# A recurrence, a router and experts on one core: dots by matmul, eight unit buffers, tables by doubling, an earlier gather and moved folds

## The edit

The loads give each unit r and k turned in one tile (rk) and k and v as rows in another (kv), in three transfers, and there are eight sets of these instead of four. The term of the current step is no longer formed from rows: GpSimd multiplies the scaled rk halves, TensorE sums them with a small matrix of u and w (uw), ScalarE copies the sums out. Scaling r and k is one VectorE instruction. The power tables are formed by doubling instead of eight scans; the first scores are issued ahead of the turned k table. The first gather reads its indices straight from ids, and the load of the first expert's w2 is issued behind it instead of ahead of it. The routing's plan is moved to other slots, its opening steps are done before the previous stage's w2 low parts, filler matmuls in the first routing are fewer, and the lo_m slices are taken earlier.

```diff
-PLAN = {1: ("count", 0), 2: ("digit", 0), 3: ("count", 1), 4: ("digit", 1), 6: ("count", 2), 7: ("digit", 2),
+PLAN = {0: ("count", 0), 1: ("digit", 0), 2: ("count", 1), 3: ("digit", 1), 5: ("count", 2), 6: ("digit", 2),
         8: ("count", 3), 9: ("digit", 3), 10: ("count", 4), 11: ("digit", 4), 13: ("count", 5), 14: ("digit", 5),
-        15: ("rows", 0), 17: ("before", 0), 22: ("tiles", 0)}
+        16: ("rows", 0), 18: ("before", 0), 22: ("tiles", 0)}
...
-        rt = [sb(f"rt{i}", [ROWS, NP, P]) for i in range(B)]
-        kt = [sb(f"kt{i}", [ROWS, NP, P]) for i in range(B)]
-        rn = [sb(f"rn{i}", [P, H, D]) for i in range(B)]
-        kn = [sb(f"kn{i}", [P, H, D]) for i in range(B)]
-        vn = [sb(f"vn{i}", [P, H, D]) for i in range(B)]
+        rk = [sb(f"rk{i}", [ROWS, 2, NP, P]) for i in range(Q)]
+        kv = [sb(f"kv{i}", [P, 2, H, D]) for i in range(Q)]
+        prod = [sb(f"prod{i}", [ROWS, NP, P]) for i in range(2)]
+        dotv = [sb(f"dotv{i}", [P, H, D]) for i in range(2)]
         att = [sb(f"att{i}", [P, 2, NP, P]) for i in range(2)]
         kturn = sb("kturn", [ROWS, NP, P])
-        rpow = sb("rpow", [ROWS, NP, P])
-        kpow = sb("kpow", [ROWS, NP, P])
+        rkpow = sb("rkpow", [ROWS, 2, NP, P])
         npow = sb("npow", [P, H, D])
-        un = sb("un", [P, H, D])
+        ut = sb("ut", [ROWS, NP])
+        uw = sb("uw", [ROWS, NP, 2])
...
+            def load(u):
+                q = u % Q
                 for par in range(2):
                     rows = slice(64 * par, 64 * par + D)
-                    sp.dma_start(rt[b][rows].rearrange("p n t -> p (n t)"), rt_d[u, par]).then_inc(s_in[b], 16)
-                    sp.dma_start(kt[b][rows].rearrange("p n t -> p (n t)"), kt_d[u, par]).then_inc(s_in[b], 16)
-                for dst, src in ((rn, rn_d), (kn, kn_d), (vn, vn_d)):
-                    sp.dma_start(dst[b][:].rearrange("p h d -> p (h d)"), src[u]).then_inc(s_in[b], 16)
+                    sp.dma_start(rk[q][rows].rearrange("p two n t -> p (two n t)"), rk_d[u, par]).then_inc(s_in[q], 16)
+                sp.dma_start(kv[q][:].rearrange("p two h d -> p (two h d)"), kv_d[u]).then_inc(s_in[q], 16)
...
+            for u in range(NU):
+                if u < Q:
+                    if u < 3:
+                        sp.wait_ge(s_gap, u + 2)
+                        sp.wait_ge(s_gapk, u + 1)
+                    else:
+                        sp.wait_ge(s_gapq, u - 2)
+                    if u >= 2:
+                        sp.wait_ge(s_in[u - 2], 48)
+                else:
+                    sp.wait_ge(s_yps, u - Q + 1)
+                    sp.wait_ge(s_stps, u - Q + 1)
+                    sp.wait_ge(s_dv, u - Q + 1)
+                load(u)
+                if u == 0:
+                    for par in range(2):
+                        sp.dma_start(ut[64 * par:64 * par + D, :], u_d[par]).then_inc(s_const, 16)
                     sp.dma_start(wg[:], wg_d.rearrange("(k p) e -> p k e", p=P)).then_inc(s_const, 16)
-            for c in range(1, NC):
-                for b in range(B):
-                    sp.wait_ge(s_y, c * B + (b - B + 1))
-                    sp.wait_ge(s_stps, c * B + (b - B + 1))
-                    load(c, b)
-                if c < NC - 1:
-                    load_shared(c - 1)
+                if u >= 2 * B and u % B == B - 1:
+                    load_shared(u // B - 2)
...
-            def products(c, b):
-                pool.wait_ge(s_in[b], (c + 1) * 112)
-                order.step(g.tensor_tensor(rn[b][:], rn[b][:], kn[b][:], ALU.mult))
-                g.tensor_tensor(kn[b][:], kn[b][:], npow[:], ALU.mult).then_inc(s_knsc, 1)
-                g.tensor_tensor(rn[b][:], rn[b][:], un[:], ALU.mult).then_inc(s_prod, 1)
-
-            def dot_v(u, b):
-                pool.wait_ge(s_dot, u + 1)
-                g.tensor_tensor(rn[b][:], vn[b][:], dot[b % 2][:].unsqueeze(2).broadcast_to([P, H, D]),
+            def products(u):
+                q = u % Q
+                pool.wait_ge(s_in[q], 48 * (u // Q + 1))
+                g.tensor_tensor(kv[q][:, 0], kv[q][:, 0], npow[:], ALU.mult).then_inc(s_knsc, 1)
+                pool.wait_ge(s_scaled, u + 1)
+                if u >= 2:
+                    pool.wait_ge(s_dot, u - 1)
+                g.tensor_tensor(prod[u % 2][:], rk[q][:, 0], rk[q][:, 1], ALU.mult).then_inc(s_prod, 1)
+
+            def dot_v(u):
+                pool.wait_ge(s_dotc, u + 1)
+                if u >= 2:
+                    pool.wait_ge(s_y, u - 1)
+                g.tensor_tensor(dotv[u % 2][:], kv[u % Q][:, 1], dot[u % 2][:].unsqueeze(2).broadcast_to([P, H, D]),
                                 ALU.mult).then_inc(s_dv, 1)
 
-            pool.wait_ge(s_const, 32)
             pool.wait_ge(s_npow, 2)
-
-            def step(c, b, first=False, last=False):
-                if not last:
-                    before = order.at
-                    products(c, b)
-                if not first:
-                    b1 = (b - 1) % B
-                    u1 = c * B + (b - 1)
-                    dot_v(u1, b1)
-
-            for b in range(B):
-                step(0, b, first=b == 0)
-            at0 = order.at
-            with pool.Fori(1, NC - 1) as c:
-                order.at = c * B + (at0 - B)
-                for b in range(B):
-                    step(c, b)
-            order.at = at0 + (NC - 2) * B
-            for b in range(B):
-                step(NC - 1, b)
-            step(NC, 0, last=True)
+            for n in range(NU + 1):
+                if n < NU:
+                    products(n)
+                if n >= 1:
+                    dot_v(n - 1)
...
-            load_weights(0, 0)
-            load_weights(0, 1)
-
             pool.wait_ge(s_logit, NU)
             pool.wait_ge(s_block, 2 * (NU - B))
             for q in range(2):
                 pool.wait_ge(s_stored[q], 16 * (NU // 2))
+            load_weights(0, 0)
+
+            def gather_first():
+                pool.sem_inc(s_seen, 1)
+                for j in range(CT):
+                    g.indirect_dma_start(out=xg[:, j, :], out_offset=None, in_=xd,
+                                         in_offset=bass.IndirectOffsetOnAxis(ap=ids[:, j:j + 1], axis=0),
+                                         bounds_check=N - 1, oob_is_err=False).then_inc(s_gath, 16)
...
-            gather(0, 1)
+            gather_first()
+            load_weights(0, 1)
...
+            def dots(u):
+                act.wait_ge(s_dot, u + 1)
+                if u >= 2:
+                    act.wait_ge(s_dv, u - 1)
+                a.copy(dot[u % 2][:], bank[:, 7, 0:E]).then_inc(s_dotc, 1)
+
+            act.wait_ge(s_zero, 1)
+            for q in range(3, Q):
+                a.copy(rk[q][:].rearrange("p two n t -> p (two n) t"),
+                       zeros[:].unsqueeze(1).broadcast_to([ROWS, 2 * NP, P])).then_inc(s_gapq, 1)
+            act.wait_ge(s_tabT, 1)
+            turned_tab = bank[:, 2, 0:NP * ROWS].rearrange("p (n r) -> p n r", r=ROWS)
+            for par in range(2):
+                a.copy(npow[:].rearrange("p (n two) d -> p n two d", two=2)[:, :, par, :],
+                       turned_tab[:, :, 64 * par:64 * par + D]).then_inc(s_npow, 1)
...
+            def scale(u):
+                q = u % Q
+                dve.wait_ge(s_in[q], 48 * (u // Q + 1))
+                v.tensor_tensor(rk[q][:], rk[q][:], rkpow[:], ALU.mult).then_inc(s_scaled, 1)
 
             dve.wait_ge(s_wt, 32)
-            order.step(v.reciprocal(powers[:, 0, :], wt[:]))
-            order.step(v.tensor_tensor(powers[:, 1, :], wt[:], wt[:], ALU.mult))
-            for k in range(2, 8):
-                order.step(v.tensor_tensor(powers[:, k, :], powers[:, k - 1, :], powers[:, k - 1, :], ALU.mult))
-            order.step(v.reciprocal(powers[:, 8, :], powers[:, 6, :]))
-            order.step(v.tensor_tensor(powers[:, 9, :], powers[:, 8, :], powers[:, 0, :], ALU.mult))
-            dve.wait_ge(s_zero, 1)
+            for k in range(7):
+                order.step(v.tensor_tensor(powers[:, k + 1, 0], powers[:, k, 0], powers[:, k, 0], ALU.mult))
+            order.step(v.reciprocal(powers[:, :, 1], powers[:, :, 0]))
+            order.inc(v.tensor_copy(rkpow[:, 0, :, 0], powers[:, 6, 1, :]))
+            order.step(v.tensor_tensor(rkpow[:, 1, :, 0], powers[:, 6, 0, :], powers[:, 0, 1, :], ALU.mult))
+            tables = rkpow[:].rearrange("p two n t -> p (two n) t")
+            for k in range(7):
+                m = 1 << k
+                order.step(v.tensor_tensor(tables[:, :, m:2 * m], tables[:, :, 0:m],
+                                           powers[:, k].rearrange("p two n -> p (two n)").unsqueeze(2)
+                                           .broadcast_to([ROWS, 2 * NP, m]), ALU.mult))
+            scale(0)
             for n in range(NP):
-                for dst, step_, start_ in ((rpow, wt[:, n:n + 1], powers[:, 9, n:n + 1]),
```

(232 more changed lines are left out.)

107 lines of the change are left out of this document (43 added, 64 removed).

## What the kernel has to compute

```python
# r, k, v: (4, 8, 768, 48); w: (8, 48) in 0.85..0.95; u: (8, 48)
for t in range(S):
    cur = einsum('bhd,bhe->bhde', u[None] * kt, vt)
    y[:, :, t] = einsum('bhd,bhde->bhe', rt, state + cur)
    state = w[None, :, :, None] * state + einsum('bhd,bhe->bhde', kt, vt)
...
# x = y as (3072, 384); 8 experts, at most cap = 384 tokens each
logits = x @ w_gate
for idx in argsort(-logits.flatten()):
    tok, e = idx // E, idx % E
    if assigned[tok] >= 0 or counts[e] >= cap:
        continue
    assigned[tok] = e
    counts[e] += 1
for e in range(E):
    mask = assigned == e
    x2[mask] = maximum(x[mask] @ w1[e], 0) @ w2[e]      # w1 384x1024, w2 1024x384
h = maximum(maximum(x2 @ m1, x2 @ m2), x2 @ m3)         # each 384x768
out = h @ m_out                                         # 768x384
```

## The kernel as it stood

| | before |
|---|---|
| median of 3 executions | 760.85 us (760.58 to 762.19) |
| the profiled execution's own time | 759.31 us |
| its span in the profile | 757.6 us |
| TensorE matmul busy | 684.9 us (90%) |
| VectorE busy | 485.8 us (64%) |
| GpSimd busy | 194.1 us (26%) |
| ScalarE busy | 191.5 us (25%) |
| hardware queue of the loads | 19168 packets, 28.53 MB |

### One profiled run, no edit

The page is one execution under the profiler, slowest core; times in us unless marked ns, Lnnn a source line. Parts: engine busy times, 40 slices in busy tenths (PEclk is TensorE's granted clock), DMA queues, the critical chain, the costliest instruction groups (busy, mean ns, idle before and its releaser), DMA issues.

```text
span 757.6 us, 16258 instructions
## 1 busy us (share of the span) xinstructions
PE 684.9 (90%) x6239; PEld 652.0 (86%) x6239; DVE 485.8 (64%) x1143; ACT 191.5 (25%) x381; POOL 194.1 (26%) x209
## 2 busy tenths in 40 slices
PE   6687877876699999999999999999999999999995
PEld 5577766766689998998899899989988999999995
DVE  7778687867766576667577665776675774254130
ACT  0122233210411431152125214311521252153111
POOL 6868767801201120122032012201220222002001
PEclk9999899975899999999999999999999999999999
DMA  8587788402301300410040014004100414000000
GB/s 207 165 267 221 207 277 251 148 22 79 120 1 57 143 32 0 166 31 31 0 187 31 10 38 160 31 0 166 31 31 0 180 38 181 29 1 31 1 1 31
DMA packets 28030, 68.28 MB, mean 90 GB/s; under 512 B 4704, under 2 KB 17888, under 8 KB 25952
## 3 DMA queue, kind: packets, MB, share of 16 engines
q1 hardware_dynamic: 19168, 28.53, 13.0%
q0 software_dynamic: 5376, 34.61, 12.3%
q10 hardware_dynamic: 3456, 4.72, 1.8%
HBM read 58.41 MB, written 9.44 MB: 90 GB/s over the span
## 4 chain that ended last, share of the span: by engine, by line
PE 70%; POOL 11%; DVE 7%; issue 6%; DMA 3%; ACT 1%; SPq 1%; POOLq 0%; DVEq 0%; ACTq 0%
PE bank L1123 22%; PE bank L1125 21%; PE bank L1124 21%; POOL rn L370 3%; POOL rn L372 3%; POOL kn L371 2%; DMA vn<-in_vn 2%; POOL rn L376 2%; PE bank L1082 2%; PE bank L1119 1%; DVE count L720 1%; PE bank L1110 1%; DVE above L706 1%; ACT hh L525 1%; PE bank L1089 1%
## 5 line engine op out<-in xcount | busy, mean ns | idle before, releaser
L409 POOL DMA_INDIRECT raw<-in_w,w_row x16 | 16.6, 1035 | 251.1 <-DVE w_row L771 180.4
L440 POOL DMA_INDIRECT out<-ot,idsc x24 | 30.5, 1273 | 187.3 <-ACT ot L551 185.1
L1123 PE MATMUL bank<-xh,w1h 128*128 128x384 f32 x192 | 67.9, 354 | 0.0
L1123 PE MATMUL bank<-hh,w2h 128*128 128x384 f32 x192 | 67.1, 350 | 0.0
L1125 PE MATMUL bank<-xh,w1l 128*128 128x384 f32 x192 | 65.3, 340 | 0.0
L1124 PE MATMUL bank<-xl,w1h 128*128 128x384 f32 x192 | 65.2, 340 | 0.0
L1125 PE MATMUL bank<-hh,w2l 128*128 128x384 f32 x192 | 64.7, 337 | 0.0
L1124 PE MATMUL bank<-hl,w2h 128*128 128x384 f32 x192 | 64.6, 336 | 0.0
L533 ACT ACTIVATE tmp_a<-bank 128x384 f32<-128x384 f32 x48 | 23.6, 492 | 149.6 <-PE bank L1125 149.6
L873 DVE TENSOR_TENSOR hl<-tmp_c,hh 128x384 fp32r<-128x384 f32 x48 | 26.8, 558 | 53.4 <-ACT hh L536 53.4
L977 PE MATMUL bank<-rt,kt 64*128 64x128 f32 x384 | 30.4, 302 | 32.4 <-DVE kt L583 28.5
(11 more groups left out here) (182 smaller groups left out, 1836.7 us busy)
## 6 DMA issues: line engine op xcount, KB each, us to landing
rt<-in_rt SPq DMA_DIRECT2D x48, 96.0 KB, 2.7
kt<-in_kt SPq DMA_DIRECT2D x48, 96.0 KB, 3.0
rn<-in_rn SPq DMA_DIRECT2D x24, 192.0 KB, 3.4
kn<-in_kn SPq DMA_DIRECT2D x24, 192.0 KB, 3.6
vn<-in_vn SPq DMA_DIRECT2D x24, 192.0 KB, 4.7
x_rows<-ysb ACTq DMA_DIRECT2D x24, 192.0 KB, 3.7
given_m<-in_m SPq DMA_DIRECT2D x3, 1152.0 KB, 7.6
given_m<-in_m_out SPq DMA_DIRECT2D x1, 1152.0 KB, 8.1
```

The costliest lines, as they stand in the source:

```text
L409: g.indirect_dma_start(out=raw[i][:], out_offset=None, in_=(w1_d, w2_d)[i], in_offset=bass.IndirectOffsetOnAxis(ap=w_row[:, 0:1], axis=0), ...
L440: g.indirect_dma_start(out=out_d, out_offset=bass.IndirectOffsetOnAxis(ap=idsc[:, j:j + 1], axis=0), in_=ot[:, j, :], in_offset=None, boun ...
L1123: pe.matmul(out, wh_, ah, start=first, stop=False)
```

## A guess before measuring

With the load stalls gone, compute was to bound the recurrence, TensorE setting the pace, and TensorE was nearly full in the experts; savings of 20 + 1 + 2 + 2 + 6 = 31 us gave 730 us, range 720 to 742 us.

## Timing with the edit

Change in run time: -4.0%.

The changed kernel takes 731.97 us in the median (729.29 to 734.04), the kernel before 761.52 us in the executions that belong to this comparison; the ratio is 0.960 (95% interval 0.9553 to 0.9647). The profiled executions have spans of 757.6 and 730.3 us, 27.3 us apart.

A forecast was written before the change was run, and what follows sets the result against it.

The forecast's parts named there:

- Step 1: Recurrence: four tiles' size instead of five, longer rows and eight sets remove nearly all DMA stalls, up to 3.80 us each.
- Step 2: Recurrence: TensorE then sets the pace at about 4.85 us a unit instead of 5.74, saving about 20 us.
- Step 3: Recurrence: TensorE gains eight small matmuls, VectorE loses its reduction, GpSimd one of four operations; no separate saving given.
- Step 4: Recurrence: tables by doubling and early scores bring about 1 us more.
- Step 5: First routing: fewer fillers ahead of the digit matmuls and lo_m slices taken out bring about 2 us.
- Step 6: After first routing: gather starts earlier, but later w2 and its low parts hold up the second slot; 2 us remain.
- Step 7: Expert stage: moved slots take some 6 us of TensorE's 10.1 us of waits for routing steps.
- The strongest counter-case: Recurrence and first expert: lower TensorE clock and late w2, 6.2 us a unit, kernel about 772 us; slower given 0.03.

## Looking back

### Why the forecast of 730 us came out, and where its terms were off

The measured 731.97 us lies beside the 730 us forecast, but that it lies so near is luck, since two errors cancel: the recurrence gave 12.5 us where 20 + 1 were expected, the experts 12.6 us where 6 were.

**The main cause** is twofold. In the recurrence it is the fifth less to load, 768 KB a unit in place of 960 KB, together with transfers that held the old kernel up. With four buffer sets and one useless transfer that restores the 960 KB, the changed kernel starts its first routing at 154.50 us, against 144.85 us with four sets alone, and takes 745.29 us against 734.53 us. Of the 9.7 us up to the routing, 2.7 are idle time of TensorE and 7.0 busy time at a mean granted clock of 0.89 in place of 0.96. From the other side, the old kernel with still lighter loads (384 KB a unit) and nothing else changed starts its first routing at 145.12 us in place of 158.08, as early as the changed kernel (145.56). In the experts it is the routing's new slots and VectorE's new order about them: put back, with the opening steps, they cost the changed kernel 15.3 us (747.27 after 731.97) and bring 18 waits of TensorE of about 0.6 us back, while the opening steps alone make 733.21 us.

**Step 1, the transfer stalls go.** Right: no wait for a load holds up TensorE any more behind the first units. But it was laid to the eight sets as much as to the bytes, and the eight sets earned nothing that could be measured: with four of them the period is 5.26 us, with eight 5.27, and the kernels take 734.53 and 731.97 us with overlapping intervals. The forecast's "up to 3.80 us" for such a stall was read from one unit; the longest wait of GpSimd for a load in the kernel before is 4.6 us.

**Step 2, the pace of 4.85 us a unit.** The undisturbed period is 4.83 us, with TensorE busy 80.00 of 85 us: the new limit was named rightly. The term of 20 us was mis-sized, because the forecast took the undisturbed pace for the mean: 12.5 us came. Over 23 periods the recurrence takes 133.06 - 11.95 = 121.1 us, 10 us more than 23 x 4.83. From 12 us to the first routing TensorE's idle time did fall by 20 us, from 33.2 to 12.9 us, but its busy time grew by 7.8 us, from 112.85 to 120.65 us, while its mean granted clock went from 0.94 to 0.91. The windows of that stretch, before and after:

```profile
12.00:158.08 146.08, 112.85 (x2487) 102.32 (x2484) 109.82 (x150) 36.11 (x101) 108.36 (x96) 0.94 0.72 214
```

```profile
12.00:145.56 133.56, 120.65 (x2796) 110.77 (x2794) 81.90 (x107) 38.75 (x124) 87.27 (x72) 0.91 0.70 199
```

The surplus lies where TensorE is granted 1.2 GHz or stands idle: the clock averages 0.60 from 12 to 28 us (1.00 in the kernel before) and one unit there takes 8.67 us; in the longest period, 10.06 us, TensorE first stands idle for 2.8 us up to 41.23 us and is then granted 0.62 and 0.53 from 42 to 46 us. The kernel before had low stretches as well, inside its 5.74 us; the forecast removed them with the stalls and priced no new ones. With the small operations that form the decay matrices (fade) moved off the time in which GpSimd works, the first of these stretches had 1.00, but 0.72 and 0.57 appeared from 40 to 46 and from 54 to 62 us, and the kernel took 731.21 us, no different. What would keep the clock up was not found.

**Step 3, the dots on TensorE.** Summing the current-step term there made one of the five tiles of a unit unnecessary, and with it the fifth of the bytes. Beyond that no gain in time is shown. The old division of work, fed with 384 KB a unit, runs at a mean of 5.10 us a unit, the new one at 5.26 to 5.27 us with its 768 KB; with 960 KB each they are at 5.74 and, with four sets, 5.56 us. VectorE's share fell from 65.40 to 49.08 of 85 us, but the work went to the engine that now sets the pace.

**Step 4, tables and early scores, 1 us.** GpSimd's first operation on a unit comes at 11.95 in place of 12.84 us: 0.9 us, right. Which of the two brought it was not tried.

**Step 5, first routing, 2 us from fewer fillers and lo_m slices taken out.** 29.81 us became 28.31 us: 1.5 us.

**Step 6, an earlier gather, 2 us after what the later load of w2 takes back.** The rows came 2.3 us sooner after their ids, and the first expert took 1.6 us longer, with a wait of 4.57 us at the second routing slot while VectorE waited for w2 and formed its low parts. The mechanism agrees with the trace; 0.7 us net remained.

**Step 7, moved slots take 6 us out of 10.1 us of TensorE's waits for routing steps.** This was too timid, and the row of waits was too small a measure: from the second expert's turned rows to the end 12.6 us went. A later expert took 69.65 us before and 67.12 us after, 2.5 us less, while its waits that the profile names sum to 2 x 0.57 + 0.63 = 1.8 us. Most of the rest is found by the distance from a count to its digit on TensorE, with the same nine matmuls between them. Before:

```profile
277.95 0.32 PE L1082 MATMUL bank<-choice,above 128*128 128x32 bf16 x6
280.53 0.18 PE L1089 MATMUL bank<-flag,digit 128*128 128x1 bf16 x1 [0.57 <-DVE flag L727]
```

and after:

```profile
261.71 0.32 PE L1092 MATMUL bank<-choice,above 128*128 128x32 bf16 x6
263.56 0.18 PE L1099 MATMUL bank<-flag,digit 128*128 128x1 bf16 x1
```

2.58 us became 1.85 us, 0.73 us for a named wait of 0.57. Three waits an expert at 0.16 us more each make some 0.5 of the missing 0.7 us (an estimate). In the windows these 0.7 us stand as busy time: TensorE is busy 67.85 us in such an expert before and 67.12 us after. Why a stop costs more than its idle time is not shown.

**The strongest counter-case**, a unit at 6.2 us through a lower clock, did not come, but it pointed at the term that fell short: 5.27 us is a third of the way there from 4.85, and its stall of the first expert by w2 came as the wait of 4.57 us. Its 772 us takes nothing off for the other terms of the sum (11 us), so it was set too high for a unit of 6.2 us.

### What to carry to other kernels

When a stage is held by its loads, ask first what each byte is for: deriving a term from tiles that are loaded anyway removed a fifth of the traffic. With four sets that was worth 10.8 us, where twice the buffers brought 2.6 us that are not clear of noise. Price a stage by its mean period with the clock that the rows grant, not by its best period, since a fuller TensorE and a changed start move the stretches of low clock. In an in-order pipeline of two engines, handle the short result that the other engine needs next ahead of the long background work: here, with the moved slots, it was worth 12.6 us where the profile named waits of 10.1 us.

### What the runs showed of the hardware

- Rows twice as long did not make the loads cheaper by the byte. By the page, the queue's packets took 13.0% of 16 x 757.6 us for 28.53 MB before, 55 us per MB, and 11.9% of 16 x 730.3 us for 23.61 MB after, 59 us per MB, with half the packets. Two other runs with the long rows come to 57 us per MB (11.2% of 16 x 745.2 us and 11.5% of 16 x 728.6 us for the same 23.61 MB), so the difference between 55 and 59 is little more than their spread.
- Loads that run far ahead delay the stores. From 12 to 50 us the DMA engines were full, and a store of a unit's rows landed after 6.7 us in the median, in place of 4.0 us in the kernel before; VectorE stood twice for it, 6.0 us in all. The Trainium skill, "DMA: Bandwidth & Descriptors", section "Queues, rings and completion order", says that an engine takes turns between its queues by whole packets; the longer landing agrees with a shared engine, though no run shows the turns themselves. The depth of the prefetch is what differs: with four sets and nothing else changed the stores landed after 3.7 us in the median in the same stretch, and VectorE never waited for one. Waits of VectorE in the changed kernel, 30 to 145 us:

```profile
DVE ysb L638 <- DMA x_rows<-ysb: 6.0, 2, 3.5
```

- A VectorE tensor_scalar of 128x48 elements took 0.87 to 1.32 us between GpSimd's operations and 0.24 us with GpSimd idle (four of them 3.87 and 0.71 us).
